# Idle products between the first transposes and ahead of score steps 0 and 1, in the two opening slots

**Profiler page.** One profiled execution on the slowest core, in us unless ns is written; L12 is line 12 of the kernel. 1 busy time (PEld: TensorE's weight loads), 2 busy tenths in 40 slices (PEclk: granted clock), 3 DMA queues, 4 the chain that ended last, 5 costly groups with the idle time before them and its releaser, 6 DMA issues.

```text
span 1358.1 us, 28940 instructions
## 1 busy us (share of the span) xinstructions
PE 1239.7 (91%) x12040; PEld 787.0 (58%) x12040; DVE 836.1 (62%) x1237; ACT 544.9 (40%) x1146; POOL 520.1 (38%) x690
## 2 busy tenths in 40 slices
PE   0476789999999999999999999999999999999999
PEld 0365556566565656656565656666565656666555
DVE  7988685675948567664957667664957666341101
ACT  2434543536362354526362354526362352421100
POOL 1505062544435252743636372743636372000000
PEclk9977789999999999999999999999999999999999
DMA  3941100101000201010010201010010100000000
GB/s 83 208 173 27 42 13 30 25 25 39 21 25 2 65 7 43 13 36 27 2 44 2 65 7 42 13 36 27 1 45 1 56 8 1 10 1 19 0 0 18
DMA packets 55522, 44.32 MB, mean 33 GB/s; under 512 B 39904, under 2 KB 45280, under 8 KB 55392
## 3 DMA queue, kind: packets, MB, share of 16 engines
q1 hardware_dynamic: 51936, 37.76, 11.0%
q10 hardware_dynamic: 3456, 4.72, 1.0%
HBM read 37.75 MB, written 7.08 MB: 33 GB/s over the span
## 4 chain that ended last, share of the span: by engine, by line
PE 42%; POOL 14%; ACT 5%; DVE 3%; issue 3%; ACTq 0%; DVEq 0%; POOLq 0%
PE mo L567 13%; PE mo L553 10%; PE mo L560 6%; PE mo L574 6%; POOL bp_tmp L409 4%; POOL bp L412 3%; POOL bp L413 2%; ACT MT L827 2%; PE sc L674 1%; POOL chain_tmp L385 1%; PE sc L651 1%; POOL un L386 1%; POOL bp_tmp L400 1%; PE tr L664 1%; PE tr L694 1%
## 5 line engine op out<-in xcount | busy, mean ns | idle before, releaser
L567 PE MATMUL mo<-x2T,w_sb 128*128 128x384 f32 x864 | 298.9, 494 | 0.0
L567 PEld LDWEIGHTS mo<-x2T,w_sb 128*128 128x128 f32 x864 | 158.0, 190 | 97.8 <-issue 1.2
L553 PE MATMUL mo<-xT,wv_sb 128*128 128x384 f32 x576 | 209.2, 500 | 0.0
L553 PE MATMUL mo<-xT,wg_sb 128*128 128x384 f32 x576 | 203.8, 490 | 0.2 <-DVE xT L1069 0.2
L560 PE MATMUL mo<-h,wo_sb 128*128 128x384 f32 x576 | 200.1, 492 | 0.0
L553 PEld LDWEIGHTS mo<-xT,wg_sb 128*128 128x128 f32 x576 | 108.0, 192 | 69.8 <-issue 1.6
L977 DVE TENSOR_TENSOR QT<-QT,MB 96x768 f32<-96x768 f32 x96 | 113.1, 1178 | 50.3 <-PE sc L645 26.4
L560 PEld LDWEIGHTS mo<-h,wo_sb 128*128 128x128 f32 x576 | 105.4, 191 | 63.3 <-issue 2.5
L553 PEld LDWEIGHTS mo<-xT,wv_sb 128*128 128x128 f32 x576 | 103.3, 191 | 57.2 <-issue 1.1
L967 DVE TENSOR_TENSOR KT<-KT,MB 96x768 f32<-96x768 f32 x96 | 121.1, 1262 | 3.4
L843 ACT COPY MK<-KT 96x768 f32<-96x768 f32 x80 | 73.9, 923 | 117.4 <-DVE KT L967 115.8
(11 more groups left out here) (149 smaller groups left out, 1831.4 us busy)
## 6 DMA issues: line engine op xcount, KB each, us to landing
kn<-in_k_dram SPq DMA_DIRECT2D x16, 288.0 KB, 4.2
qn<-in_q_dram SPq DMA_DIRECT2D x16, 288.0 KB, 4.2
out_dram<-x2T ACTq DMA_DIRECT2D x24, 192.0 KB, 1.9
un<-in_a_re_dram SPq DMA_DIRECT2D x15, 288.0 KB, 3.2
un<-in_a_im_dram SPq DMA_DIRECT2D x15, 288.0 KB, 3.4
w_sb<-in_moe_w_dram SPq DMA_DIRECT2D x3, 1152.0 KB, 13.0
v_turned<-in_v_dram SPq DMA_DIRECT2D x8, 288.0 KB
vc<-in_v_dram SPq DMA_DIRECT2D x32, 72.0 KB, 2.3
```

Of the source, the lines that this page charges most:

```text
L553: last = nc.tensor.matmul(mo[bank][:, 0:TOK], w[:, c, g * P:(g + 1) * P], xT[:, c, :], start=c == 0, stop=c == KM - 1)
L567: last = nc.tensor.matmul(mo[bank][:, 0:TOK], w3_sb[i][:, c, g * P:(g + 1) * P], x2T[:, c, :], start=c == 0, stop=c == KM - 1)
```

**Starting point.**

| stretch, us | PE busy | VectorE busy | ScalarE busy | GpSimd busy | clock |
|---|---|---|---|---|---|
| 40 to 50 (slot 0, transposes) | 5.27 | 9.61 | 7.19 | 1.27 | 1.00 |
| 50 to 60 (S 0, S 1) | 4.37 | 9.83 | 4.46 | 9.22 | 1.00 |
| 60 to 70 | 7.08 | 7.37 | 2.60 | 8.24 | 1.00 |
| 80 to 90 | 8.69 | 8.91 | 7.05 | 0.00 | 0.55 |
| 100 to 110 (slot 1, transposes) | 5.74 | 8.88 | 8.51 | 4.36 | 0.67 |
| 110 to 120 (S 0, S 1) | 4.87 | 7.92 | 4.16 | 9.06 | 0.50 |
| 120 to 130 | 8.80 | 9.45 | 2.64 | 5.33 | 0.91 |
| 200 to 240 | 40.00 | 23.62 | 12.71 | 13.63 | 1.00 |
| whole span, share | 91% | 62% | 40% | 38% | 0.98 |

**Task.**

```python
for t in range(S):                      # recurrence, state D x D per head
    ar, ai = (a_re_n[:, :, t, :, None], a_im_n[:, :, t, :, None])
    new_re = ar * S_re - ai * S_im
    new_im = ar * S_im + ai * S_re
    kv = np.einsum('bhd,bhe->bhde', k[:, :, t], v[:, :, t])
    S_re, S_im = (new_re + kv, new_im)
    y[:, :, t] = np.einsum('bhd,bhde->bhe', q[:, :, t], S_re)
...
g = x @ w_gate                          # layer 1: 384 -> 1536 -> 384
silu = g * (1.0 / (1.0 + np.exp(-g)))
x = silu * (x @ w_val) @ w_out
...
h = np.maximum(np.maximum(x @ w1, x @ w2), x @ w3)   # layer 2: 384 -> 768 -> 384
out = h @ w_out
```

**Patch.** In slots 0 and 1, four idle products stand ahead of each of the turns 1 to 5, before TensorE's wait for a free PSUM buffer, and eight idle products stand also ahead of score steps 0 and 1. `is_early(b, p)` is true for slots 0 and 1.

```diff
@@ -606,6 +606,8 @@
                         pe.wait_ge(m_ready, per_slot(b, p, 1, 1))
                     if i == TURNS // 2:
                         pe.wait_ge(q_rot, per_slot(b, p, 1, 1))
+                    if is_early(b, p) and i:
+                        idle_work(4)
                     wait(pe, tr_drained[tr_at(p, i)], tr_value(b, p, i) - 1)
                     for jj in range(4):
                         last = nc.tensor.transpose(tr[tr_at(p, i)][:, jj * P:(jj + 1) * P],
@@ -615,7 +617,7 @@
                     step_n = a[1]
                     bank = step_n % 2
                     out = sc[:, bank, :]
-                    if is_early(b, p) and step_n >= 2:
+                    if is_early(b, p):
                         idle_work(8 if step_n < STEPS - 1 else 4)
                     if step_n == 0:
                         for f in (TURNS - 2, TURNS - 1):
```

**After the run.** Change in run time: +0.26%.

The changed kernel takes 1364.34 us (median of 10 runs, 1362.3 to 1366.75), the kernel before 1360.7 us in the same comparison (10 runs, 1359.17 to 1362.28). The ratio is 1.0026 with a 95% interval of 1.0017 to 1.0035: slower, by about 3.6 us. The profiled execution of the changed kernel took 1366.75 us, the longest of its ten, with a span of 1365.0 us, so its trace shows a loss (6.9 us in the span) that is larger than the typical one.

The account below looks back on a forecast made before the run. The prediction held that TensorE does not bound the kernel where the change acts: slot 0's +1.4 us on ScalarE is absorbed, slot 1's -0.2 too, leaving 0 plus a few tenths for contention: 1360.2 us, range 1357.8 to 1361.9.

Parts of the forecast that it names:

- Four idle products cost 1.9 or 1.0 us, and the clock comes up during the turns of slot 0: Ahead of turns 1 to 5: four products cost 1.9 us (low clock) or 1.0 (high); clock up because TensorE no longer pauses.
- The slower outcome that the prediction named: Slot 0's turns stay at low clock, drains end some 6 us late, 4 us outlast VectorE's idle: 1364 us; slower 0.09.
- ScalarE's drains of slot 0 end about 1.4 us later: Slot 0: turn 1 moves from 43.4 to about 45.3 us, so ScalarE waits some 1.4 us and its drains end later.
- Score steps get cheaper and TensorE gains 1.7 us ahead of step 2, with VectorE perhaps 0.3 us behind: Slot 0: score step 0 gets cheaper; the 3.78 us idle-product stretch becomes 2.05; VectorE stays perhaps 0.3 us behind.
- VectorE's 1.92 us of idle ahead of the first scan absorbs the delay of slot 0: Slot 0: VectorE idles 1.92 us anyway, as the next factors' transposes wait for GpSimd's unchanged chain; the delay ends there.
- Slot 1 gives nothing back and costs nothing: Slot 1: turn 1 ends before ScalarE wants it; TensorE's gain of about 0.2 us turns into waiting for GpSimd.

**Why the prediction was wrong.**

The main cause of the measured outcome: **the added idle products used up TensorE's supply of instructions at a moment when the DMA engines were full with the loads of the weights, so that score step 1 of slot 0 stopped halfway and waited for the next block of instructions.** In the changed kernel TensorE stopped at 58.50 us and resumed at 64.61 us; the 16,384-byte packet of the profile's instruction queue that comes ahead of this moved from 61.91 to 62.99 us. Before, TensorE reached the same place of its stream at 63.41 us and resumed at 63.76 us, behind a packet that had moved from 61.38 to 62.46 us. With the added work kept at its length but in a quarter of the instructions, the kernel took 1361.16 us against 1360.52 us, no loss; the change takes 1364.34 us.

The prediction was 1360.2 us, no change, in a range of 1357.8 to 1361.9 us; the time is 1364.34 us against 1360.7 us. Step by step:

- *Four idle products cost 1.9 or 1.0 us, and the clock comes up during the turns of slot 0.* Right: 1.91 us for the first group, 1.06 us for the second and all later ones. In two other executions (one with the added products in slot 0 alone, one of the changed kernel with all weight loads moved behind slot 0's score steps) the second group too took 1.92 us, and the third 1.06 us. The slower outcome that the prediction named, 1364 us with the clock staying low through the turns, gave nearly the measured time by another mechanism, one that did not happen. It did happen in a kernel with idle products of 16 columns: the clock stayed low, score step 0 began at 57.65 us in place of 54.31 us, and the time was 1366.04 us.
- *ScalarE's drains of slot 0 end about 1.4 us later.* Mis-sized: its drain of turn 1 moved from 44.07 to 44.64 us, and the last drain ended 0.56 us later (54.76 against 54.20 us), or 0.72 us if the 0.16 us by which the execution was ahead are added. The prediction had turn 1 end at 45.3 us, which gives 1.2 and not 1.4 us against the 44.07 us; it ended at 44.60 us, as the clock rose already during it (it took 0.75 us).
- *Score steps get cheaper and TensorE gains 1.7 us ahead of step 2, with VectorE perhaps 0.3 us behind.* This is the step that failed. Score step 0 did take 1.02 us in place of 1.51 us. But the idle products ahead of step 2 took 3.45 us and not 2.05 us, and step 2 began at 68.47 us in place of 62.75 us. The sum took TensorE's instructions to be at hand always and had no term for a wait for them; that wait was 6.12 us, in the midst of score step 1. The trace of the kernel before showed that they were not always at hand: in the midst of score steps 2, 4 and 6, where a run of equal matmuls waits for no other engine, it had pauses of 0.35, 0.49 and 1.00 us put down to "issue", 126 or 127 matmuls apart, with the DMA engines fully busy. They were short and were passed over, but they marked a margin of 0.35 us below zero: whatever made TensorE reach that place sooner could only lengthen the pause, and whatever added instructions ahead of it moved an earlier step behind it.
- *VectorE's 1.92 us of idle ahead of the first scan absorbs the delay of slot 0.* Not as told. The drains' delay never reached VectorE: before, the last drain ended 0.78 us ahead of the operation that needs it (54.20 and 54.98 us), and that slack took it up (54.76 and 54.89 us). The 1.92 us were used up by the pause, which was larger: VectorE waited 7.56 us for score steps where it had waited 0.67 us, and that scan started 3.95 us later.
- *Slot 1 gives nothing back and costs nothing.* Right: with the added products in slot 1 alone the kernel took 1360.75 us against 1360.52 us, and with them in slot 0 alone 1364.36 us against 1361.24 us, ratio 1.0027 against 1.0026 for the whole change.

That the DMA load is a part of the cause is shown by moving the weight loads behind slot 0's score steps: in the changed kernel score step 1 then ran through, and step 2 began at 61.94 us in place of 68.47 us. The instruction packet moved 0.8 us after TensorE had entered the preceding block (56.05 and 55.22 us), where with the early loads it moved 7.0 us after (61.91 and 54.96 us). The times of this pair, 1361.32 us with the change and 1360.7 us without, do not settle it by themselves, since their ratios to the kernel before, 1.0007 and 0.9996, differ by 0.0011 with an uncertainty of 0.0013.

The block length agrees with what the Trainium skill says: "Advanced Engine Details and Errata", section "ISA Cache", has lines of 16 KB or 256 instructions in the sequencer's cache. The traces here show pauses 126 or 127 matmuls apart with as many weight loads, and the instruction queue of the profile moved 1.56 MB in 95 packets, 16.4 KB each. On the sharing of the DMA engines, the Trainium skill's "DMA: Bandwidth & Descriptors", section "Queues, rings and completion order", says that a DMA engine takes turns between the queues that have work, a packet at a time. No run here shows the turns themselves; what the runs show is that the late block went away when the loads did.

Open stays what sets the instant at which the block's packet moves. In the six kernels measured that load the weights early (before, changed, wide products, narrow products, slot 0 alone, slot 1 alone) TensorE entered the preceding block at 54.9 to 57.8 us, and the packet began at 60.92 to 61.91 us whatever that instant was; TensorE resumed at 63.46 to 64.61 us. The DMA rate (176 GB/s from 35 to 61 us in the kernel before, 374 GB/s from 61 to 81 us) passes 250 GB/s, counted from 50 us on, in the microsecond from 59 us in three of them, from 60 us in the two with slot 0 unchanged, and from 61 us in the changed kernel, and they resumed in the same order: 63.46 to 63.55, 63.76, 64.61 us. That the block waits behind the slow transfers of that first stretch is argued from this, not tried. Also open is why the profiled execution lost more than the typical one; two of its terms are seen, the pause and state updates at the low clock (2.13 us each against 1.19 us).

**What to carry to other kernels.**

An idle product costs time and also instructions: where it has to fill a wait, use few wide ones (one of 512 columns for four of 128 here, at the same 1.0 us), above all while large loads run. Before adding instructions to an engine, look for "issue" pauses in the midst of a run of equal instructions, count the records between them, and work out which step the next boundary falls into after the change. A short pause there is not a small cost but a used-up margin. The packets of the instruction queue, if the trace has them, show when a block came. And a wait absorbs only delays that fit in it: 1.92 us of idle did not hide a stop of 6 us.

**What the runs showed that was not expected.**

- TensorE can stop at fixed places of its instruction stream, behind matmul records 220 or 221, 346 to 348 and 473 or 474. With the early loads all six kernels stop at the first place (0.31 to 6.12 us), four of them at the others; with the loads late (DMA share at most 0.03 from 50 to 85 us) no kernel stops at any. All 14 of these pauses end 1.27 to 1.62 us behind the end of a packet of the instruction queue.
- A fall of the clock came with the long pause: the granted clock was 0.50 from 62 to 68 us, and the eight idle products behind the 6.12 us took 3.45 us in place of 2.05 us.
- At the low clock four products of 16 columns are hardly cheaper than four of 128 (1.73 against 1.91 us). In the kernel that had them the operations of slot 0 kept the lengths of the low clock up to score step 0, which took 1.51 us, as in the kernel before, against 1.02 us with products of 128 columns.
